# Two fused MLP layers behind a linear attention: moved tasks in the attention stage and token pairs of 512 and 384 columns in the second layer

**Profile.** One profiled execution on the slowest core, in us unless ns is written; L12 is line 12 of the kernel. 1 busy time (PEld: TensorE's weight loads), 2 busy tenths in 40 slices (PEclk: granted clock), 3 DMA queues, 4 the chain that ended last, 5 costly groups with the idle time before them and its releaser, 6 DMA issues.

```text
span 1723.3 us, 23832 instructions
## 1 busy us (share of the span) xinstructions
PE 1694.6 (98%) x8954; PEld 1497.5 (87%) x8954; DVE 1013.7 (59%) x1523; ACT 568.8 (33%) x952; POOL 569.8 (33%) x444
## 2 busy tenths in 40 slices
PE   7999999999999999999999999999999999999999
PEld 6999999999988888888889898888898898888887
DVE  6677666657576778788767466446555455222220
ACT  5543333333232323333334333323333334212220
POOL 3553233323102224342246644556445521000000
PEclk9999999999999999999999999999999999999999
DMA  7675446444373343334342223242222245343341
GB/s 251 202 227 168 148 146 196 160 144 161 115 244 92 122 162 121 117 122 123 116 146 77 99 99 104 76 145 78 97 96 77 78 153 181 122 147 122 122 134 49
DMA packets 136722, 230.10 MB, mean 134 GB/s; under 512 B 12192, under 2 KB 59808, under 8 KB 136608
## 3 DMA queue, kind: packets, MB, share of 16 engines
q1 hardware_dynamic: 136608, 228.57, 40.4%
HBM read 143.59 MB, written 84.93 MB: 133 GB/s over the span
## 4 chain that ended last, share of the span: by engine, by line
PE 88%; POOL 4%; issue 2%; DVE 2%; ACT 1%; DMA 1%; SPq 0%; ACTq 0%; POOLq 0%; DVEq 0%
PE bank L1593 15%; PE bank L1595 14%; PE bank L1594 14%; PE bank L1679 7%; PE bank L1681 7%; PE bank L1680 7%; PE bank L1751 6%; PE bank L1750 6%; PE bank L1749 6%; PE bank L1567 3%; PE bank L1586 2%; PE bank L1582 1%; PE bank L1614 1%; PE bank L1615 1%; PE bank L1616 1%
## 5 line engine op out<-in xcount | busy, mean ns | idle before, releaser
L1593 PE MATMUL bank<-TR,SW 128*128 128x460 f32 (+1 forms) x840 | 310.4, 370 | 2.1 <-ACT group L1145 1.8
L1595 PE MATMUL bank<-TR,SW 128*128 128x460 f32 (+1 forms) x840 | 309.8, 369 | 0.0
L1594 PE MATMUL bank<-TR,SW 128*128 128x460 f32 (+1 forms) x840 | 309.8, 369 | 0.0
L1593 PE MATMUL bank<-TAR,SA 128*128 128x288 f32 x784 | 247.6, 316 | 2.4 <-ACT hb L1055 2.0
L1594 PE MATMUL bank<-TAR,SA 128*128 128x288 f32 x784 | 232.0, 296 | 0.0
L1595 PE MATMUL bank<-TAR,SA 128*128 128x288 f32 x784 | 231.4, 295 | 0.0
L1679 PE MATMUL bank<-GH,W 128*128 128x512 f32 x576 | 224.3, 389 | 0.7 <-DVE GH L1319 0.7
L1681 PE MATMUL bank<-GH,W 128*128 128x512 f32 x576 | 224.1, 389 | 0.0
L1680 PE MATMUL bank<-GH,W 128*128 128x512 f32 x576 | 224.1, 389 | 0.0
L1593 PEld LDWEIGHTS bank<-TR,SW 128*128 128x128 f32 x840 | 157.6, 188 | 21.9 <-issue 3.1
L1595 PEld LDWEIGHTS bank<-TR,SW 128*128 128x128 f32 x840 | 157.6, 188 | 16.8
(11 more groups left out here) (145 smaller groups left out, 2810.2 us busy)
## 6 DMA issues: line engine op xcount, KB each, us to landing
h_scratch<-hb SPq DMA_DIRECT2D x128, 288.0 KB, 2.6
hst<-h_scratch SPq DMA_DIRECT2D x144, 256.0 KB, 2.7
AR<-a_scratch SPq DMA_DIRECT2D x54, 512.0 KB, 3.7
a_scratch<-group SPq DMA_DIRECT2D x96, 230.0 KB, 2.0
xst<-xn_scratch SPq DMA_DIRECT2D x16, 920.0 KB, 5.0
xn_scratch<-x SPq DMA_DIRECT2D x9, 1024.0 KB, 5.3
out<-ost SPq DMA_DIRECT2D x36, 256.0 KB, 4.5
kt<-in_k SPq DMA_DIRECT2D x28, 320.0 KB, 4.4
```

Of the source, the lines that this page charges most:

```text
L1593: nc.tensor.matmul(ps[:, 0:w], w_hi[:, cc], x_hi[:, c], start=opens and c == 0, stop=False, skip_group_check=True)
L1594: nc.tensor.matmul(ps[:, 0:w], w_lo[:, cc], x_hi[:, c], start=False, stop=False, skip_group_check=True)
L1595: last = nc.tensor.matmul(ps[:, 0:w], w_hi[:, cc], x_lo[:, c], start=False, stop=c == 1, skip_group_check=True)
```

**Timings so far.**

| | us |
|---|---|
| time, median of 3 (lowest, highest) | 1723.85 (1723.55, 1724.77) |
| the profiled execution's own time | 1725.0 |
| its span | 1723.3 |
| TensorE busy | 1694.6 (98%) |
| TensorE weight load busy | 1497.5 (87%) |
| VectorE busy | 1013.7 (59%) |
| ScalarE busy | 568.8 (33%) |
| GpSimd busy | 569.8 (33%) |

**Task.**

```python
def _attn_ref(q, k, v):                       # [8, 8, 576, 64]
    q_s = np.exp(q - np.max(q, axis=-1, keepdims=True))
    q_s = q_s / (np.sum(q_s, axis=-1, keepdims=True) + 1e-09)
    k_s = np.exp(k - np.max(k, axis=2, keepdims=True))
    k_s = k_s / (np.sum(k_s, axis=2, keepdims=True) + 1e-09)
    kv = np.einsum('bhsd,bhse->bhde', k_s, v)
    return np.einsum('bhsd,bhde->bhse', q_s, kv)

def _moe_ref(x, w_in, w_out):                 # 4608 tokens, 512 -> 2048 -> 512
    r = np.maximum(x @ w_in, 0.0)
    return (r * r) @ w_out

def _moe2_ref(x, w_gate, w_val, w_out, rms_g):  # 512 -> 1536 (gate and value) -> 512
    xn = x / np.sqrt(np.mean(x * x, axis=-1, keepdims=True) + 1e-06) * rms_g
    g = xn @ w_gate
    silu = g * (1.0 / (1.0 + np.exp(-g)))
    return silu * (xn @ w_val) @ w_out
```

**Modification.** It has six parts. In the attention stage the transposed key maxima (KM) and what reads them stand one step later (KM -4 to -3, readKM -3 to -2, kexp -2 to -1). From the third batch on, the sum of T4 stands at step 57 instead of 60 on GpSimd, its splits at 60 and 62 instead of 62 and 64, and those of B22 one step earlier. The splits of the first down weights stand three steps later. The statistics of the last token tile, seven operations on GpSimd at group 6, are spread over groups 2 to 6, and what follows them moves along. The token pairs of the second layer are 512, 384, 512, 384, 512 columns wide instead of 460 four times and 464. To make room for buffers of 512, one of the two A21 buffers shares its place with `ssqhi` (its load for m = 1 waits for the statistics' matmul), and `ident` is placed inside the attention's area.

```diff
+STAT_END = 212288
-UNIT_PE = [("KM", -4), ("Q0", 0), ("Q1", 1), ("KV", 2), ("X0", 6), ("X1", 7)]
-UNIT_DVE = [("qmax", -10), ("qsum", -6), ("qinv", -6), ("kmax", -9), ("readKM", -3), ("readKV", 3)]
-UNIT_ACT = [("qexp", -7), ("kexp", -2), ("readQ0", 1), ("readQ1", 2), ("readX0", 7), ("readX1", 8)]
+UNIT_PE = [("KM", -3), ("Q0", 0), ("Q1", 1), ("KV", 2), ("X0", 6), ("X1", 7)]
+UNIT_DVE = [("qmax", -10), ("qsum", -6), ("qinv", -6), ("kmax", -9), ("readKM", -2), ("readKV", 3)]
+UNIT_ACT = [("qexp", -7), ("kexp", -1), ("readQ0", 1), ("readQ1", 2), ("readX0", 7), ("readX1", 8)]
...
-def add_batches(table, what, at):
+def add_batches(table, what, at, second, later):
     for b in range(1, B):
-        for i, n in at:
+        for i, n in at + (second if b == 1 else later):
             table.setdefault(start_of(b) + n - STEPS, []).append((what, b, i))
...
-add_batches(ACT_AT, "split", [(B11, 28), (T2, 49), (T1, 51), (B21, 52), (T3, 55), (T4, 62), (B22, 64)])
-add_batches(DVE_AT, "split", [(B11, 29), (T2, 50), (T1, 52), (B21, 53), (T3, 57), (T4, 64), (B22, 66)])
-add_batches(POOL_AT, "sum", [(T1, 30), (T2, 47), (T3, 51), (T4, 60)])
+add_batches(ACT_AT, "split", [(B11, 28), (T2, 49), (T1, 51), (B21, 52), (T3, 55)], [(T4, 62), (B22, 64)], [(T4, 60), (B22, 63)])
+add_batches(DVE_AT, "split", [(B11, 29), (T2, 50), (T1, 52), (B21, 53), (T3, 57)], [(T4, 64), (B22, 66)], [(T4, 62), (B22, 65)])
+add_batches(POOL_AT, "sum", [(T1, 30), (T2, 47), (T3, 51)], [(T4, 60)], [(T4, 57)])
...
-    ACT_AT.setdefault(LAST_A + 27 + 7 * _p, []).append(("w2", 0, _p))
-    DVE_AT.setdefault(LAST_A + 28 + 7 * _p, []).append(("w2", 0, _p))
+    ACT_AT.setdefault(LAST_A + 30 + 7 * _p, []).append(("w2", 0, _p))
+    DVE_AT.setdefault(LAST_A + 31 + 7 * _p, []).append(("w2", 0, _p))
...
-TQ = 460
-PAIRS = [(2 * TQ * i, TQ) for i in range(4)] + [(8 * TQ, (B * S - 8 * TQ) // 2)]
+PAIRS = [(0, 512), (1024, 384), (1792, 512), (2816, 384), (3584, 512)]
...
-LAST_STAT = 6
+LAST_STAT = 2
...
-        A21, at = place("A21", at, [P, 2, QC])
+        A21 = [None] * 2
+        A21[0], at = place("A21_0", at, [P, QC])
...
         ssqhi, at = place("ssqhi", at, [P, TB], F32R)
+        A21[1], _ = place("A21_1", at, [P, QC])
         ssqlo, at = place("ssqlo", at, [P, TB], F32R)
-        stat_end = at
+        assert at <= STAT_END
+        stat_end = at = STAT_END
...
+                if m == 1:
+                    sp.wait_ge(var_ready, NT - 1)
...
-            def sums(u):
-
-                pool.wait_ge(ev_done, KC * (u + 1))
-                if u:
-                    pool.wait_ge(var_ready, u)
-                    pool.wait_ge(xn_done, KC * u)
+            def square_sums(u, c):
+
                 step = STAT_OPS * u
-                nc.gpsimd.tensor_tensor(ssq[:, :], x2[:, 0], x2[:, 0], ALU.mult).then_inc(ssq_step, 1)
-                for c in range(1, KC):
+                if c == 0:
+                    pool.wait_ge(ev_done, KC * (u + 1))
+                    if u:
+                        pool.wait_ge(var_ready, u)
+                        pool.wait_ge(xn_done, KC * u)
+                    nc.gpsimd.tensor_tensor(ssq[:, :], x2[:, 0], x2[:, 0], ALU.mult).then_inc(ssq_step, 1)
+                else:
                     if c > 1:
                         pool.wait_ge(ssq_step, step + 2 * c - 1)
                     nc.gpsimd.tensor_tensor(sq[:, :], x2[:, c], x2[:, c], ALU.mult).then_inc(ssq_step, 1)
                     pool.wait_ge(ssq_step, step + 2 * c)
                     nc.gpsimd.tensor_tensor(ssq[:, :], ssq[:, :], sq[:, :], ALU.add).then_inc(ssq_step, 1)
+
+            def sums_lo(u):
+
                 pool.wait_ge(ssq_hi, u + 1)
                 nc.gpsimd.tensor_tensor(ssqlo[:, :], ssq[:, :], f(ssqhi[:, :]), ALU.subtract).then_inc(ssq_lo, 1)
...
-                if q == LAST_STAT:
-                    sums(NT - 1)
+                if 0 <= q - LAST_STAT < KC:
+                    square_sums(NT - 1, q - LAST_STAT)
+                if q == LAST_STAT + KC:
+                    sums_lo(NT - 1)
...
-                if q == LAST_STAT + 1:
+                if q == LAST_STAT + 4:
                     squares_hi(NT - 1)
...
-                if q == LAST_STAT + 3:
+                if q == LAST_STAT + 6:
                     standard(NT - 1)
...
-                if q == LAST_STAT + 2:
+                if q == LAST_STAT + 5:
                     sum_squares(NT - 1)
```

More of the change, by code:

```diff
@@ L302, in build @@
         ssqhi, at = place("ssqhi", at, [P, TB], F32R)
+        A21[1], _ = place("A21_1", at, [P, QC])
         ssqlo, at = place("ssqlo", at, [P, TB], F32R)
-        stat_end = at
+        assert at <= STAT_END
+        stat_end = at = STAT_END
         ones, at = place("ones", at, [P, P], F32R)
-        ident, at = place("ident", at, [P, P])
         gv, at = place("gv", at, [P, KC])
@@ L357, in build @@
                 HB[which][i], at = place(f"hb{which}_{i}", at, [P, S])
+        ident, at = place("ident", at, [P, P])
         assert at <= stat_end
@@ L636, in load_raw @@
                     sp.wait_ge(mm_done, prod_no(FIRST_Q[TURN] + m - GQ, B22))
-                sp.dma_start(A21[:, m % 2], wB_d[m, :, 3 * QC:4 * QC]).then_inc(w_raw[m % 2], 16)
+                sp.dma_start(A21[m % 2][:, :], wB_d[m, :, 3 * QC:4 * QC]).then_inc(w_raw[m % 2], 16)
                 sp.dma_start(raw(m, 0, 3), wB_d[m, :, 0:3 * QC].rearrange("p (i n) -> p i n", i=3)).then_inc(w_raw[m % 2], 16)
@@ L906, in w_sums @@
                 pool.wait_ge(w_raw[m % 2], 32 * (m // 2 + 1))
-                nc.gpsimd.tensor_tensor(raw(m, 3)[:, 0], raw(m, 2)[:, 0], A21[:, m % 2], ALU.add).then_inc(s_sum, 1)
-                nc.gpsimd.tensor_tensor(raw(m, 5)[:, 0], raw(m, 0)[:, 0], A21[:, m % 2], ALU.subtract).then_inc(s_sum, 1)
+                nc.gpsimd.tensor_tensor(raw(m, 3)[:, 0], raw(m, 2)[:, 0], A21[m % 2][:, :], ALU.add).then_inc(s_sum, 1)
+                nc.gpsimd.tensor_tensor(raw(m, 5)[:, 0], raw(m, 0)[:, 0], A21[m % 2][:, :], ALU.subtract).then_inc(s_sum, 1)
                 pool.wait_ge(s_sum, 4 * m + 1)
@@ L925, in _ @@
             for u in range(NT - 1):
-                sums(u)
+                for c in range(KC):
+                    square_sums(u, c)
+                sums_lo(u)
                 for which in X0_SUM.get(u + 1, ()):
@@ L1514, in _ @@
                 value2(q)
-                turn = q - LAST_STAT - 6
+                turn = q - LAST_STAT - 8
                 if turn in (0, 1):
```

**After the run.** The kernel now needs 0.64% less time.

| | before | after |
|---|---|---|
| time, median us (lowest, highest) | 1723.88 (1723.55, 1724.77) | 1712.82 (1711.43, 1714.60) |
| ratio, 95% interval | | 0.9936 [0.9918, 0.9953] |
| span of the profiled execution | 1723.3 | 1709.7 |
| TensorE busy | 1694.6 | 1682.8 |

The kernel is 11.1 us faster. The profiled execution of the kernel after is the fastest of its four, 1711.43 us, and that of the kernel before, 1725.0 us, was longer than any of its four in the table; so the spans lie 13.6 us apart and not 11.1. Lines moved down: 1593 to 1595 are now 1606 to 1608, 1055 is 1068, 1145 is 1158, 984 is 997, 1299 is 1312.

The account below looks back on a forecast made before the run. The prediction took TensorE to bound the kernel everywhere, busy for 98% of the span. Removed waits of 15.3 us plus 1 from widths minus 3 of new waits gave 13 us, so 1711.0 us, between 1706.0 and 1718.0.

Parts of the forecast that it names:

- 15.3 us of waits that leave: TensorE's waits for queries' copy, key maxima, hb with its clock fall, and group: 6.0 + 3.8, 3.7 and 1.8 us won.
- 1 us from the widths: Second layer's 2520 matmuls: mean 0.2057 us at 512 and 384 columns against 0.206 at 460, about 1 us less.
- 3 us of new waits: Second layer: GpSimd's differences delay TensorE at four narrow-to-wide turns and in fuller groups 2 to 5, 3 us charged.
- the 3.8 us that the table of waits names: Attention stage: twelve waits of 0.3 us of the key maxima for a bank filled at the same step go, 3.8 us.
- all six waits of 1.0 us for the queries' copy: Attention stage: keys' product waits for ScalarE's copy behind the T4 split, which waits for GpSimd; all go, 6.0 us.
- 3.7 us: Stretch of the hb wait: 48 matmuls ran where 76 or 77 are usual; 28 x 0.13 = 3.7 us won.
- three steps of 0.8 us cover a wait of 2.0 us: Wait for hb: moving the down weights' split three steps of about 0.8 us later covers its 2.0 us.
- The 1.5 us of the forecast that was clock: In the hb wait's stretch the granted clock also fell to 0.83; counted within the 3.7 us in all.
- the forecast's terms (1.8 + 1 - 3): Second layer: 1.8 us from spread squares, about 1 us from widths, less 3 us for turns and fuller groups.
- the spread win 1.8 us by itself: Last squares: seven GpSimd operations cause 1.8 us of waits for group; spread out they should cost nothing.

**Why the prediction was right in its total, and wrong in the size of its terms.**

The prediction was 1711.0 us, between 1706 and 1718, and the kernel takes 1712.8 us. It summed 15.3 us of waits that leave, 1 us from the widths and 3 us of new waits. The direction and the sum hold; the parts do not. That the sum came out within 2 us is luck: the key maxima and the widths gave 3 and 4 us more than forecast, and T4, the splits and the turns 3 to 4 us less each.

**The main cause is the attention stage, and in it the key maxima.** By the first starts of its products the stage went from 405.5 to 396.0 us; 1.5 us of that is a fall of TensorE's clock that the trace before has and the trace after has not. With the key maxima moved one step later and nothing else, the stage took 398.7 us and the kernel 7.2 us less than before (1718.2 against 1725.4, ratio 0.9956 [0.9943, 0.9968]). The prediction priced this at the 3.8 us that the table of waits names, twelve times 0.3. That was the mis-sized term: the table counts idle time from the modelled end of a matmul, while 0.72 us passed from the last start to the next at those twelve places where 0.13 us is usual, 12 x 0.59 = 7.1 us. From batch to batch the stage takes 1.10 us less, six times, 6.6 us. The key maxima needed a bank filled one step earlier, which ScalarE was still copying behind its copy of a block product; one more block product of TensorE in between hides that.

**T4 gave about a third of what was forecast.** The prediction took all six waits of 1.0 us for the queries' copy. The change leaves the first batch alone, so only five leave, and TensorE then waits about 0.5 us for VectorE's split of T4 in those batches, since VectorE is busy with the queries' sums and reciprocals. With the sum of T4 and the splits of T4 and B22 put back alone, a batch takes 58.46 us instead of 58.02, five times, 2.2 us; the whole stage was 3.4 us longer in the trace, the rest of it in gaps at its end. In the times the difference is too small to be told. The prediction has no term for the wait on VectorE.

**The later splits of the down weights show no gain.** The prediction expected 3.7 us, with the step that three steps of 0.8 us cover a wait of 2.0 us. The wait stayed, 1.8 us. Between the kernel with the key maxima alone and the one with these later splits as well (and T4 at its old steps), the stage is 398.7 and 399.4 us: the gaps at its end grew by 2.2 us, and a fall of the clock worth 1.5 us is missing. In the kernel after they are 1.0 us over the kernel with the key maxima alone. No run moved these splits by themselves, so what they do alone stays open. What ended the wait before was the arrival of 1 MB of weights; after, it is ScalarE's copy of hidden units waiting 5.35 us for a store that the same queue issued behind the weights. When the weights were issued behind the stores instead, that gap left and 2.3 us appeared at the start of the down-projection, and the total stayed within its interval. The splits no longer wait for their weights, but the queue is as busy as before there (DMA share 0.8 to 0.9), and other work waits for it. The 1.5 us of the forecast that was clock did come in the profiled execution: before, behind 2.31 us between starts, fourteen matmuls ran 0.24 us apart instead of 0.13; after, with 2.07 us between starts, none did. The kernel with the key maxima alone has 2.17 us there and a granted clock of 0.83. No run shows that the change keeps the clock up: elsewhere it fell behind 2.16 us and stayed behind 2.69 us.

**The widths gave more than forecast, and cost more.** The prediction divided 20 us by the 97 matmuls counted in a window and got 0.206 us for 460 columns. That window lies in the fifth pair, which is 464 wide:

```profile
1200.09 0.38 PE L1595 MATMUL bank<-TR,SW 128*128 128x464 f32 x1
1219.77 0.37 PE L1595 MATMUL bank<-TR,SW 128*128 128x464 f32 x1
```

In those 20 us of the kernel before 95 matmuls start, 0.210 us each; the window counts 97, since it adds the matmuls that only reach into it, and so its rate is too fast. Over the whole stage 460 and 464 took 0.2073 and 0.2101 us, 512 and 384 took 0.2272 and 0.1737 (long waits left out). That is 2016 x 0.2073 + 504 x 0.2101 = 523.8 us before and 1512 x 0.2272 + 1008 x 0.1737 = 518.6 us after, 5.2 us less instead of 1. Against it stand the turns from a narrow to a wide pair, as forecast in kind: GpSimd needs 5.8 us for two differences of 1024 elements, and the narrow group's product waits behind them. TensorE stood 1.6 to 2.2 us from start to start there, four times, 6.1 us over the usual step. The forecast was 3 us. One distance of 2.2 us, the wait of 1.8 us at the last squares, and the small ones at the old turns left, so that all waits of the stage went from 4.2 to 6.7 us while the matmuls went from 521.2 to 516.1 us: 2.5 us won where the forecast's terms (1.8 + 1 - 3) give a loss of 0.2.

**Widths and squares pay together.** The second layer took, in us:

| | squares at once | squares spread |
|---|---|---|
| 460 and 464 | 525.4 | 526.5 |
| 512 and 384 | 527.8 | 522.9 |

Of the 527.8 us, 1.6 are a fall of the clock; the other three cells have none. Two more kernels with one of these second layers took 526.6 and 524.4 us, and there too 1.6 us are a fall of the clock; without it they lie within 0.4 us of the cell they belong to. So with the new widths the spread saved 3.4 us of waits, and with the old ones the waits are 1.6 us more (4.2 and 5.8); that pair of kernels differs in the attention stage too, so for the old widths the cost of the spread is read from the traces and not shown by a run of its own. The prediction had the spread win 1.8 us by itself. With 460 columns a wait of 2.3 us stands in group 6 instead; with 512 the first groups last 9.5 us and GpSimd keeps up. With the squares at once, its run of 9 us falls into groups of 7.3 us and TensorE waits 4.0 us.

Added up by traces: key maxima -6.8, T4 -3.4, splits of the weights with the gaps at the stage's end +0.7 (+2.2 of gaps, -1.5 of clock), second layer -2.5, which is -12.0, and -1.8 from the start of the execution, which also varies between kernels that do not differ there. The median moved by 11.1 us, and the four times of the kernel after span 3.2 us, so the parts are good to about 1 us each.

**What to carry to other kernels.**

Price a wait of TensorE by the distance between matmul starts against the usual distance, not by the idle time of the table; for short waits behind pipelined matmuls it can be twice as much. Before you count a removed wait as won, ask what stands ahead of the same work on the next engine, and whether the wait was for an instruction's place or for data that a busy DMA queue brings; moving an instruction did nothing about the latter here. Two changes of an engine's load (the width of a group, the place of extra work) should be tried together, as one can lose alone what it wins with the other. And before you compare two traces by stage, take out the stretches in which the granted clock fell, about 1.6 us each here: that was as much as some of the effects looked for.

**What the runs showed of the hardware.**

The distance between starts of float32r matmuls is not a straight line in the columns. At 384 and 512 it is columns/2.4 GHz plus 13.3 ns; at 448, 460, 464 and 480 it is 1.7 to 6.7 ns more, so that 448 columns can cost as much as 460 (0.2067 us). One width keeps one value over a whole pair of groups and can have another in the next pair (448: 0.2027 or 0.2067), and 464 alternates between 0.205 and 0.215. What causes it is open; only six widths were seen.

The Trainium skill, page "TensorE: Matmul & The Clock Gate", section "Wait — 56ns, not 53.3ns?", puts the distance at the columns over 2.4 GHz plus about 2.5 ns for its matmuls. Here the operands are float32r and the rest is 13.3 ns or more (0.2267 us at 512), so the measured figures decide.

Whether TensorE's clock falls behind a gap is not settled by the gap alone. In the eight traces, behind the first 30 us and before the last instruction, it fell to its lower level, 1.2 GHz, seven times, each time 0.7 to 1.5 us behind the end of a gap of 2.16 to 4.31 us between starts; behind five gaps of 2.07 to 2.69 us it did not fall, and none of the gaps of 1.6 to 1.8 us cost any clock. The second layers of two kernels that are alike there show both, at the same turn and the same gap of 2.19 us: first the kernel after, then the one with the weights' load behind the stores.

```profile
990.00:1000.00 10.00, 8.20 (x39) 1.00 0.22 78
```

```profile
990.00:1000.00 10.00, 8.20 (x32) 0.83 0.11 41
```

A fall lasted for nine to fourteen matmuls and cost 1.5 to 1.6 us, whatever the width: behind 4.31 us nine starts were 0.32 us apart instead of 0.173 at 384 columns, behind 2.62 us six were 0.43 us apart instead of 0.227 at 512. The Trainium skill, page "TensorE: Matmul & The Clock Gate", says in "What's actually happening" that the throttled state is the default and that activity releases it; the direction agrees with these rows.
